# Attention stages placed side by side between expert-layer products, with query transposes in the accumulators' banks

### What is the reference?

```python
# q, k, v: (8 batches, 8 heads, 576, 64); k and v are averaged over groups of 8 rows -> 72 rows
scores = scale * np.matmul(q, k_p.transpose(0, 1, 3, 2))
scores = scores - np.max(scores, axis=-1, keepdims=True)
attn = np.exp(scores)
attn = attn / (np.sum(attn, axis=-1, keepdims=True) + 1e-09)
attn_out = np.matmul(attn, v_p)
x = attn_out.transpose(0, 2, 1, 3).reshape(4608, 512)
h = x @ w_in;  g = h * (1.0 / (1.0 + np.exp(-h)));            y = g @ w_out        # first layer, 512 -> 2048 -> 512
h = y @ w_in2; g = h * np.clip(h + 3.0, 0.0, 6.0) / 6.0;      out = g @ w_out2     # second layer, the same sizes
```

### What was edited?

In `PLAN` (steps 1 to 6) the turn of the next tile's queries is put at the same place as the scores ahead of it, and the turn of the next tile's probabilities at the same place as the values ahead of it; some events move by one or two places. TensorE then has attention events at 12 places of a step where it had 20. In `PLAN_FIRST` (step 0) one turn moves to the place of the values ahead of it. The turned queries of these steps go to banks 6 and 7, the accumulators' (4 for the 64-row tile), and waits are added on both sides of that sharing.

```diff
--- before.py
+++ after.py
@@ -59,18 +59,18 @@
 
 
 
-PLAN = {1: [("kt",), ("qt", 0)], 3: [("s", 0)], 4: [("qt", 1)], 5: [("s", 1)], 6: [("qt", 2)], 7: [("s", 2)],
-        U + 2: [("qt", 3)], U + 4: [("s", 3), ("exp", 0, 3)], U + 5: [("norm", 0), ("qt", 4)], U + 6: [("exp", 3, 4)],
-        U + 7: [("s", 4)], U + 8: [("norm", 1)], U + 10: [("norm", 2), ("pt", 0)], U + 12: [("pv", 0), ("norm", 3)],
-        U + 13: [("pt", 1)], U + 14: [("exp", 4, 5)], U + 15: [("pv", 1)], U + 16: [("pt", 2), ("norm", 4)],
-        U + 18: [("pv", 2)], U + 19: [("pt", 3)], U + 21: [("pv", 3)], U + 22: [("pt", 4)], U + 24: [("pv", 4)]}
+PLAN = {1: [("kt",), ("qt", 0)], 3: [("s", 0), ("qt", 1)], 5: [("s", 1), ("qt", 2)], 7: [("s", 2), ("qt", 3)],
+        U + 3: [("s", 3), ("qt", 4)], U + 4: [("exp", 0, 3)], U + 5: [("norm", 0)], U + 6: [("s", 4), ("exp", 3, 4)],
+        U + 8: [("norm", 1)], U + 9: [("pt", 0)], U + 10: [("norm", 2)], U + 12: [("pv", 0), ("pt", 1), ("norm", 3)],
+        U + 13: [("exp", 4, 5)], U + 15: [("pv", 1), ("pt", 2), ("norm", 4)], U + 18: [("pv", 2), ("pt", 3)],
+        U + 21: [("pv", 3), ("pt", 4)], U + 24: [("pv", 4)]}
 
 PLAN_FIRST = {1: [("kt",), ("qt", 0)], 2: [("exp", -1, 0)], 3: [("norm", -1), ("s", 0)], 4: [("pt", -1), ("qt", 1)],
               5: [("pv", -1), ("s", 1)], 6: [("qt", 2)], 7: [("s", 2)], U + 2: [("qt", 3)], U + 4: [("s", 3), ("exp", 0, 3)],
               U + 5: [("norm", 0), ("qt", 4)], U + 6: [("exp", 3, 4)], U + 7: [("s", 4)], U + 8: [("norm", 1)],
               U + 10: [("norm", 2)], U + 12: [("pt", 0), ("norm", 3)], U + 14: [("pv", 0), ("exp", 4, 5)],
               U + 15: [("pt", 1)], U + 16: [("norm", 4)], U + 17: [("pv", 1), ("pt", 2)], U + 19: [("pv", 2), ("pt", 3)],
-              U + 21: [("pv", 3)], U + 22: [("pt", 4)], U + 24: [("pv", 4)]}
+              U + 21: [("pv", 3), ("pt", 4)], U + 24: [("pv", 4)]}
 
 
 def plan(s):
@@ -92,6 +92,7 @@
 
 
 
+
 def banks_of(e):
     kind, c = e[0], e[1] % CT
     if kind == "kt":
@@ -99,7 +100,9 @@
     if e[1] == FIRST:
         return ()
     if kind == "qt":
-        return (1 if c < 3 else 8 - c,)
+        if e[1] < 2 * CT:
+            return (1 if c < 3 else 8 - c,)
+        return ((6, 7, 6, 7, 4)[c],)
     if kind == "s":
         return (2, 3) if c == 3 else (0, 1)
     if kind == "pt":
@@ -109,7 +112,7 @@
 
 def bank_uses():
 
-    counts, before, by_step = [0] * 6, {}, []
+    counts, before, by_step = [0] * 8, {}, []
     for s in range(FREE):
         for place in range(END + 1):
             for e in events(s, place):
@@ -251,7 +254,7 @@
         acc = [ctx.enter_context(nc.psum_tensor(f"acc{i}", [P, 512], fp32)) for i in range(2)]
 
 
-        banks = ab + zw + xy
+        banks = ab + zw + xy + acc
         first_q_bank = [ab[0], xy[0], xy[1], acc[0], xy[0]]
         first_s_banks = [(ab[0], ab[1]), (xy[0], zw[0]), (xy[1], zw[1]), (ab[0], ab[1]), (acc[0], acc[1])]
         first_p_banks = [(xy[0], zw[0]), (xy[1], zw[1]), (xy[0], zw[0]), (xy[1], zw[1])]
@@ -337,7 +340,7 @@
 
         xy_read = sem("xy_read")
         acc_read = sem("acc_read")
-        bank_read = [sem(f"bank_read{i}") for i in range(6)]
+        bank_read = [sem(f"bank_read{i}") for i in range(8)]
 
         def w1_source(ps, p):
             if ps == 0:
@@ -657,6 +660,8 @@
                 if f == 0:
                     if s == 0 and j < 2:
                         pe.wait_ge(first_x_copied, CT)
+                    if 1 <= s < FREE and j < 2:
+                        pe.wait_ge(bank_read[6 + j], USED[s][6 + j])
                     if s > FREE:
                         pe.wait_ge(acc_read, NK * (s - 1) + j + 1)
                     elif s == FREE and j >= 2:
@@ -726,7 +731,9 @@
                 for bank in mine:
                     if BEFORE[kind, t, bank]:
                         pe.wait_ge(bank_read[bank], BEFORE[kind, t, bank])
-                    if bank >= 4:
+                    if bank >= 6:
+                        pe.wait_ge(acc_read, NK * (b - 1))
+                    elif bank >= 4:
                         pe.wait_ge(xy_read, NPAIR * b)
                     elif bank >= 2:
                         pe.wait_ge(h_done, NPAIR * b)
```

### What did one profiled run look like?

One profiled execution on the slowest core, in us unless ns is written; L12 is line 12 of the kernel. 1 busy time (PEld: TensorE's weight loads), 2 busy tenths in 40 slices (PEclk: granted clock), 3 DMA queues, 4 the chain that ended last, 5 costly groups with the idle time before them and its releaser, 6 DMA issues.

```text
span 1722.3 us, 27457 instructions
## 1 busy us (share of the span) xinstructions
PE 1684.0 (98%) x11104; PEld 1511.6 (88%) x11104; DVE 1034.8 (60%) x1567; ACT 725.6 (42%) x1182; POOL 329.8 (19%) x431
## 2 busy tenths in 40 slices
PE   7789999999999999999999999999999999999999
PEld 6769888888989999999999899999998899999998
DVE  5757567556645655555555765555556766666664
ACT  3645555555454533333333444333344533333332
POOL 4176336434303500000005300000006200000000
PEclk9899999999999999999999999999999999999999
DMA  7233334333222322222223311111112322222221
GB/s 190 74 104 105 111 94 112 107 98 112 80 77 86 124 85 74 74 74 74 74 74 123 98 50 50 49 50 50 49 50 98 123 74 74 75 79 80 80 78 52
DMA packets 129838, 145.83 MB, mean 85 GB/s; under 512 B 47536, under 2 KB 74416, under 8 KB 129712
## 3 DMA queue, kind: packets, MB, share of 16 engines
q1 hardware_dynamic: 77888, 127.42, 22.6%
q10 hardware_dynamic: 51824, 16.65, 3.9%
HBM read 96.86 MB, written 47.19 MB: 84 GB/s over the span
## 4 chain that ended last, share of the span: by engine, by line
PE 89%; DVE 5%; ACT 2%; issue 1%; DMA 1%; POOL 1%; ACTq 0%; SPq 0%; DVEq 0%; POOLq 0%
PE zw L597 7%; PE zw L599 7%; PE zw L598 7%; PE acc L671 6%; PE xy L597 5%; PE xy L599 5%; PE xy L598 5%; PE acc L673 5%; PE acc L672 5%; PE acc L678 4%; PE acc L677 4%; PE acc L679 4%; PE att L679 4%; PE att L678 4%; PE att L677 4%; PE att L671 2%
## 5 line engine op out<-in xcount | busy, mean ns | idle before, releaser
L1161 DVE TENSOR_TENSOR g_lo<-g_raw,g_hi 128x1024 fp32r<-128x1024 f32 x144 | 196.7, 1368 | 7.8 <-ACT g_raw L877 7.8
L865 ACT COPY x_sum<-xy 128x256 f32<-128x256 f32 x144 | 52.5, 365 | 308.7 <-PE xy L599 308.5
L1128 DVE TENSOR_TENSOR x_sum<-xy,x_sum 128x256 f32<-128x256 f32 x144 | 60.5, 420 | 196.1 <-ACT x_sum L865 196.1
L597 PE MATMUL xy<-xr_hi,w1r_hi 128*128 128x256 f32 x576 | 167.4, 291 | 7.2 <-DVE xs_lo L1200 5.1
L671 PE MATMUL acc<-g_hi,w_hi 128*128 128x512 f32 x400 | 166.4, 416 | 0.0
L599 PE MATMUL xy<-xr_hi,w1r_lo 128*128 128x256 f32 x576 | 163.5, 284 | 0.0
L598 PE MATMUL xy<-xr_lo,w1r_hi 128*128 128x256 f32 x576 | 163.5, 284 | 0.0
L673 PE MATMUL acc<-g_hi,w_lo 128*128 128x512 f32 x400 | 156.9, 392 | 0.0
L672 PE MATMUL acc<-g_lo,w_hi 128*128 128x512 f32 x400 | 156.6, 392 | 0.0
L517 POOL TENSOR_TENSOR w_sum<-w_raw 128x256 f32<-128x256 f32 x16 | 16.1, 1006 | 727.2 <-DMA w_raw<-in_moe_w_in_dram 727.2
L1152 DVE TENSOR_TENSOR g_raw<-zw,x_sum 128x512 f32<-128x512 f32 x144 | 99.0, 688 | 92.2 <-PE zw L599 92.2
(11 more groups left out here) (184 smaller groups left out, 4842.2 us busy)
## 6 DMA issues: line engine op xcount, KB each, us to landing
partial<-y_stage SPq DMA_DIRECT2D x72, 256.0 KB, 2.0
y_part<-partial SPq DMA_DIRECT2D x18, 1024.0 KB, 5.9
x_raw<-first_layer_t SPq DMA_DIRECT2D x18, 1024.0 KB, 7.7
x_raw<-attended_t SPq DMA_DIRECT2D x10, 1024.0 KB, 8.1
first_layer_t<-y_stage SPq DMA_DIRECT2D x36, 256.0 KB, 2.0
out_dram<-y_stage SPq DMA_DIRECT2D x36, 256.0 KB, 2.0
w_raw<-in_moe_w_in_dram SPq DMA_DIRECT2D x16, 512.0 KB, 4.2
kv_stage<-in_v_dram SPq DMA_DIRECT2D x56, 144.0 KB
```

What stands on the lines that cost most here:

```text
L597: nc.tensor.matmul(dst, s_hi[i], m_hi[i], start=first and i == 0, stop=False, skip_group_check=True)
L1161: nc.vector.tensor_tensor(g_lo[:, p], g_raw[:, p % 2], g_hi[:, p].bitcast(fp32), ALU.subtract)\
```

### What were the times without the change?

| what | value |
|---|---|
| time, median of three | 1722.51 us |
| the profiled execution's own time, and its span | 1724.1 us, 1722.3 us |
| TensorE busy (matmul) | 1684.0 us, 98% of the span, 11104 instructions |
| VectorE, ScalarE, GpSimd busy | 1034.8 us (60%), 725.6 us (42%), 329.8 us (19%) |
| granted TensorE clock, mean | 0.995 |
| chain that ended last | PE 89%, DVE 5%, ACT 2%, all others 1% or less |

### What was expected?

TensorE was taken to bound the kernel, 98% of the span. 1722.5 us less 1.9 us and less 2 us gave about 1718.8 us, range 1716.4 to 1721.3 us.

### Faster or slower?

The kernel needs nearly the same time, 0.39% less.

The changed kernel takes 1716.08 us (median of six runs, 1715.46 to 1717.31), against 1722.66 us for the kernel before beside it: ratio 0.9961, 95% interval 0.9949 to 0.9974, or 6.6 us less. The forecast of 1718.8 us had the direction right, and its range ended at 1716.4 us, 0.3 us above the time.

A forecast was written before the change was run, and what follows sets the result against it.

The forecast's parts named there:

- the bank wait: Steps 1 to 6, third query transpose waiting for VectorE to read bank 1: gone, 0.35 us five or six times, about 1.9 us.
- the joins: Values joined to turns of probabilities: 0.05 us from each of four per step, 0.15 us more at the 64-row turn, about 2 us.
- Its premise: Values groups on TensorE: the drain after values stays, so joining values to a turn removes little of their 0.35 us overhead.
- no gain by placement for full-array groups: Scores joined to query transposes on TensorE: nothing gained by the joining itself.
- the danger that did not come: Rival: ScalarE's first exponentials 1.5 us later, turns of probabilities waiting 1 us per step, 1724.5 us; chance of slower 0.06.

### Why the forecast had the direction and missed the size

**The main cause of the 6.6 us.** The kernel is bound by TensorE, and steps 1 to 6, which carry attention beside the layers, became 6.67 us shorter, with the same instructions and the same clock. Two waits on that engine that fell away account for 3.15 us (2.54 and 0.61 us). Joins that put a group using 64 rows or columns of the array next to another attention group account for 3.0 us: 1.26 us where the values meet the 64-row turn, 1.4 us where they meet a full turn, 0.35 us where the fourth scores meet the 64-row query turn. The last 0.4 us are spread outside the groups.

**The steps that failed.** The forecast's sum was 3.9 us of gain: 1.9 us for the bank wait and 2 us for the joins. Both terms were too small, by 0.6 and 1.0 us, a second wait of 0.6 us was left out, and so were the 0.4 us outside the groups.

**Right: the bank wait, but too small.** The third query's turn waited for VectorE to read scores out of the bank that it was to write. The forecast took 0.35 us for each, five or six times, 1.9 us in all; it was 0.40 to 0.50 us in all six steps, 2.54 us. The 0.35 us were read rightly up to the turn's first pass (0.47 us behind the product ahead instead of 0.12 us), but the second pass then comes 0.164 us later instead of 0.109 us, 0.05 us more each time. And step 1, which stands before the window of 200 to 900 us, had the longest wait, 0.50 us. The "0.20" of idle time in the trace begins at the modelled end of the product ahead, so it is half of the 0.40 us lost. With the banks changed and nothing moved, the kernel took 1720.86 us against 1722.84 us, and its six steps were 2.54 us shorter.

**Missed: a second wait.** The forecast read one step (step 4) in detail, where every group of values cost 1.235 us. In steps 1 to 3 the third one cost 1.46 us, because ScalarE had not yet copied the turned probabilities. In step 3 of the kernel before, TensorE's rows and then ScalarE's:

```profile
298.99 0.40 PE L673 MATMUL acc<-g_hi,w_lo 128*128 128x512 f32 x1
299.54 1.09 PE L710 MATMUL xy<-pt,v_pool 72*64 72x128 f32 x16 [0.16 <-ACT pt L986]
```

```profile
298.34 1.06 ACT L986 COPY pt<-zw 72x512 f32<-72x512 f32 x2
```

The values start 0.55 us after the product ahead, where they start 0.32 us after it in step 4. With a turn joined to the values ahead, three units and not two lie between a turn and its values, and the wait went: 0.6 us. The list of TensorE's waits between 200 and 900 us had it, at less than half of what it cost, and the forecast's sum had no term for it:

```profile
PE xy L710 <- ACT pt L986: 0.3, 2, 0.2
```

**Right in kind, too small: the joins.** The forecast took 0.05 us for each of four joins of values and a turn and 0.15 us more for the last, 2 us in all. Measured: 0.21 us for the last, with the 64-row turn, as forecast, and 0.08 us for each full turn, 2.66 us in all. Its premise was that the loss behind the values stays as it is; that loss became smaller by nearly half, from 0.21 us ahead of a product to 0.13 us ahead of a full turn. The fourth scores joined to the 64-row query turn gave 0.35 us, which the sum did not have (0.2 us of it is the late second pass of those scores, the rest the join). With only the turns joined to values the kernel took 1719.57 us against 1722.84 us, its steps 3.55 us shorter, the second wait among them. That the moves into cheap neighbours and not the number of returns matter is shown three ways: scores joined to full-array query turns cost 1.421 us against 1.418 us apart; with the turn ahead of the values the join cost 2.10 us instead of 2.03 us; and one more cut, between the turns of the keys and of the first queries (72 and 128 rows of the array), cost 0.04 us a step.

**Right: no gain by placement for full-array groups, and banks as the condition.** With queries right behind the scores but still in the scores' own bank, TensorE waited 1.5 and 3.0 us at a time and the kernel took 1758.87 us.

**Right: the danger that did not come.** The fear was that the fifth query's copy, now ahead of the first exponentials on ScalarE, would leave the first turn of probabilities without its norm. Its group costs 0.875 to 0.878 us, as before: there is no wait. It was near: with each next turn put ahead of the values, the first such pair (the second tile's turn and the first tile's values) waited up to 0.7 us in five of six steps, and the gain was down to 2.6 us.

**What 0.2 us is.** Values (64 columns of the array) cost 1.235 us for 16 passes at 0.055 us, 0.36 us over; the 64-row turn 0.774 us for eight at 0.060 us, 0.29 us over; turns and scores that use all rows of the array and more than 64 columns, none. That puts a price of 0.15 to 0.18 us on each passage into or out of such a group. It fits the joins: where two such groups meet, one passage of four goes (0.21 us), and with the values of two tiles side by side and the 64-row turn behind them, three of six go (0.58 us, 0.19 us each). The Trainium skill, TensorEngine Tiling (Array Packing), section "Key Properties", says: "Changing tiling mode (not just tile) drains the TensorE". The trace agrees as far as the loss stands around the groups of 64 rows or columns, 0.29 to 0.36 us for each, and not around the full ones. By that rule values followed by a full turn would save nothing, having as many changes joined as apart, but 0.08 us were measured. The trace shows where they are: behind the values a product of 512 columns is followed by the next after 0.34 us instead of 0.23 us, while the first pass of a turn is followed after 0.14 us instead of 0.11 us. The loads of the array's weights (PEld) fit this. First the kernel before, values followed by a product, then the changed kernel, values followed by a full turn:

```profile
356.98 0.19 PEld L671 LDWEIGHTS acc<-g_hi,w_hi 128*128 128x128 f32 x1 [0.17 <-issue]
357.08 0.19 PEld L672 LDWEIGHTS acc<-g_lo,w_hi 128*128 128x128 f32 x1
```

```profile
347.11 0.81 PEld L707 LDWEIGHTS zw<-ident,p_sb 128*72 128x72 f32 x8 [0.17 <-issue]
```

Between products a load stands 0.23 us ahead of its matmul (357.08 us, for the one at 357.32 us). Behind values it starts only with its matmul (356.98 and 347.11 us), and there a product's load takes 0.19 us, a turn's first load 0.11 us: the difference is nearly the 0.08 us. That this is the cause is likely and not shown, since no run changed the loads alone. The cause of the 0.4 us outside the groups is open.

**The cause, turned to use.** With two tiles' values side by side, so that a step has three groups of values instead of five, and ScalarE's copies in an order that does not hold them behind the store of its one output buffer, the kernel took 1712.12 us, ratio 0.9930 (0.9916 to 0.9943). With the same plan for TensorE but ScalarE's first order it took 1727.62 us: a group that finds its input missing costs more than the passages it saves.

### What carries over to other kernels?

When small products are threaded between large ones on a saturated TensorE, read their cost from start to start, in each of the stages and not in one: waits that differ by step hide in a step that was not looked at. Merge groups that use less than the array's rows or columns with each other (0.2 us per passage saved here); groups that use the full array cost nothing beyond their passes here (0.04 us at most for a cut), so they can stand wherever their banks and inputs allow. Before a merge, see that each product's bank and input are released by then, and that the copy which releases them does not stand behind a slower one in its engine's order.

### What did the runs show of the chip that was not expected?

Waits of TensorE cost more than their own length where the clock falls. With the queries joined in bank 1 the granted clock, full through steps 1 to 6 of the kernel before, fell near the end of five of the six 3.0 us waits (from 0.6 us before to 1.3 us behind it). Busy time by stretch, columns as above:

```profile
300.00:335.00 35.00, 34.82 (x253) 28.06 (x253) 18.92 (x36) 17.74 (x33) 4.19 (x7) 1.00 0.28 85
335.00:351.00 16.00, 11.51 (x95) 11.07 (x93) 9.59 (x18) 6.88 (x12) 12.93 (x23) 0.98 0.51 131
351.00:358.00 7.00, 6.96 (x48) 6.96 (x49) 1.27 (x3) 1.62 (x4) 4.46 (x10) 0.80 0.36 101
358.00:400.00 42.00, 42.00 (x299) 34.10 (x297) 25.67 (x46) 23.18 (x41) 10.01 (x16) 1.00 0.29 88
```

Between 335 and 351 us TensorE was busy for 11.5 of 16 us, with the waits of 1.5 and 3.0 us in it; then the mean clock is 0.80 over 7 us, a part of them at the lower of the two levels, 1.2 instead of 2.4 GHz. The four passes of the turn behind the wait came 0.232 us apart in this step, and 0.128 us apart behind the shorter wait. At 0.80 the 7 us lost 1.4 us; five such dips in the six steps (mean clock 0.990 against 0.995 for the kernel before) are some 7 us of the 36 us by which this version was slower, beside 27 us of waits.
